# Spreading a gate's small operations through the step list, with new waits and another engine for the last store

**Profiler page.** One profiled execution on the slowest core, in us unless ns is written; L12 is line 12 of the kernel. 1 busy time (PEld: TensorE's weight loads), 2 busy tenths in 40 slices (PEclk: granted clock), 3 DMA queues, 4 the chain that ended last, 5 costly groups with the idle time before them and its releaser, 6 DMA issues.

```text
span 811.2 us, 17368 instructions
## 1 busy us (share of the span) xinstructions
PE 722.7 (89%) x6320; PEld 670.6 (83%) x6320; DVE 476.6 (59%) x1181; ACT 297.8 (37%) x773; POOL 170.7 (21%) x247
## 2 busy tenths in 40 slices
PE   4778898999998888899999869899999988889994
PEld 4657787999998777899898868799899977789994
DVE  4965775466563587447565468636666458744221
ACT  1124685222112388421211349722212238842110
POOL 5975754100000014400000002411000000440000
PEclk9999999999999999999999989999999989999998
DMA  9995000032623200003435300001442120000000
GB/s 140 165 285 114 1 1 2 1 59 42 98 41 70 72 1 2 1 1 69 70 63 77 100 1 1 1 1 38 63 75 24 31 69 1 2 1 1 20 20 20
DMA packets 119677, 37.44 MB, mean 46 GB/s; under 512 B 114896, under 2 KB 114912, under 8 KB 119584
## 3 DMA queue, kind: packets, MB, share of 16 engines
q1 hardware_dynamic: 112288, 24.78, 19.5%
q0 software_dynamic: 4128, 11.03, 4.3%
q10 hardware_dynamic: 3168, 0.39, 0.5%
HBM read 25.17 MB, written 4.72 MB: 37 GB/s over the span
## 4 chain that ended last, share of the span: by engine, by line
PE 67%; DVE 10%; issue 8%; ACT 4%; POOL 3%; DVEq 0%; ACTq 0%; POOLq 0%
PE psum L1103 19%; PE psum L1117 18%; PE psum L1005 5%; PE psum L1008 3%; PE psum L1042 3%; PE psum L944 2%; PE psum L1078 2%; DVE x_all L707 2%; PE psum L960 2%; PE psum L924 2%; PE psum L1058 2%; ACT x_all L583 2%; PE psum L1025 1%; PE psum L1027 1%; DVE qk L707 1%
## 5 line engine op out<-in xcount | busy, mean ns | idle before, releaser
L1103 PE MATMUL psum<-qk,w 128*128 128x256 f32 x1296 | 184.4, 286 | 0.0
L1117 PE MATMUL psum<-w,qk 128*128 128x384 f32 x864 | 179.1, 344 | 3.4 <-ACT share L583 2.3
L1103 PEld LDWEIGHTS psum<-qk,w 128*128 128x128 f32 x1296 | 168.2, 188 | 3.0 <-issue 1.2
L1117 PEld LDWEIGHTS psum<-w,qk 128*128 128x128 f32 x864 | 145.0, 188 | 8.8 <-issue 4.3
L872 DVE SCALAR_TENSOR_TENSOR qk<-psum,qk 128x256 fp32r<-128x256 f32 x144 | 60.6, 421 | 145.3 <-ACT qk L668 144.9
L668 ACT ACTIVATE qk<-psum 128x256 fp32r<-128x256 f32 x144 | 55.2, 384 | 228.9 <-PE psum L1103 228.9
L707 DVE TENSOR_TENSOR x_all<-psum,x_all 128x512 fp32r<-128x512 f32 (+3 forms) x152 | 74.7, 509 | 30.5 <-ACT x_all L583 29.8
L583 ACT ACTIVATE x_all<-psum 128x512 fp32r<-128x512 f32 (+3 forms) x152 | 65.8, 455 | 44.5 <-PE psum L972 26.3
L707 DVE TENSOR_TENSOR qk<-psum,qk 64x384 fp32r<-64x384 f32 (+1 forms) x88 | 48.9, 555 | 54.6 <-ACT qk L583 53.5
L568 POOL DMA_DIRECT2D out_dram<-x_wide x24 | 13.2, 554 | 315.6 <-DVE x_wide L879 315.2
L628 ACT ACTIVATE px<-psum,nm 128x640 f32<-128x640 f32 (+2 forms) x96 | 61.0, 635 | 25.0 <-DVE nm L826 24.0
(11 more groups left out here) (123 smaller groups left out, 987.0 us busy)
## 6 DMA issues: line engine op xcount, KB each, us to landing
q_swap<-qk SPq DMA_DIRECT2D x32, 192.0 KB, 3.3
ld<-in_alpha_dram SPq DMA_DIRECT2D x24, 192.0 KB, 3.3
ld<-in_q_dram SPq DMA_DIRECT2D x24, 192.0 KB, 4.3
ld<-in_k_dram SPq DMA_DIRECT2D x24, 192.0 KB, 4.8
w_in<-in_moe_w_ch_dram POOLq DMA_DIRECT2D x6, 768.0 KB, 10.9
out_dram<-x_wide POOLq DMA_DIRECT2D x24, 192.0 KB, 2.3
ldv<-in_v_dram SPq DMA_DIRECT2D x22, 96.0 KB, 4.2
ldv<-in_v_dram SPq DMA_DIRECT2D x22, 64.0 KB, 3.5
```

The costliest lines, as they stand in the source:

```text
L1103: ins = mm(bank(B_UP[m % 2], MT), w1[:, wa, kt, f * P:(f + 1) * P], xnt[:, xa, kt, c0:c0 + MT], start=kt == 0 and wa == xa == HI, stop=kt ...
L1117: ins = mm(bank(B_ACC[t], DM), hid(m)[:, ha, t * P:(t + 1) * P], w2[:, wa, f, :], start=f == 0 and ha == wa == HI, stop=f == FT - 1 and wa ...
```

**Old kernel.**

| what | us |
| --- | --- |
| median of 3 runs | 812.0 |
| runs | 811.58 to 816.91 |
| the profiled execution | 813.22 |
| its span in the profile | 811.2 |
| TensorE matmul busy | 722.7 (89%) |
| VectorE busy | 476.6 (59%) |
| ScalarE busy | 297.8 (37%) |
| GpSimd busy | 170.7 (21%) |

**Computes.**

```python
# 1. linear attention with a decaying state
state = alpha[:, :, t, :, None] * state + einsum('bhd,bhe->bhde', k[:, :, t], v[:, :, t])
y[:, :, t] = einsum('bhd,bhde->bhe', q[:, :, t], state)
# 2. four softmax-attention experts of width 64, weighed by a top-2 gate
logits = x @ w_gate
topk = argpartition(-logits, 2)[..., :2]; w = softmax over the two chosen
for e in range(4):
    a = softmax(causal(scale * (x @ wq[e]) @ (x @ wk[e]).T))
    out += (w of e where e is chosen) * (a @ (x @ wv[e]) @ wo[e])
# 3. layer norm and a two-product block, with the input added
xn = (x - mean) / sqrt(var + 1e-6) * g_ln
out = x + relu(xn @ w_ch1) @ w_ch2          # 384 -> 1536 -> 384
```

**Modification.** The gate's 17 steps are put one by one between the steps that follow the last value projection: one before the first key projection, and one after each of the next steps. Of the six weight pieces, one instead of two follows the gate on GpSimd, and one each follows the first three weighings. Loads of alpha get semaphores of their own (`la0`, `la1`), so that the transposes of alpha, and with them the scans, wait for alpha only. The first two loads of v move from ScalarE's queue to SP's, behind the first loads of alpha, q and k. The last batch's rows are stored by SP. The second product (`down`) does the three matmuls of one sum and then those of the other, and counts each sum, so that VectorE adds the first while the second is under way. Two copies of raw weights on ScalarE move from behind chunk 2 to behind chunk 3 of the first linear attention.

```diff
-    for at, run in ((K_FROM + 1, range(GATE_EXP, GATE_STEPS + 1)), (K_FROM, range(GATE_EXP))):
-        at = MIXTURE.index(("project", at)) + 1
-        MIXTURE[at:at] = [("gate", i) for i in run]
+    at = MIXTURE.index(("project", K_FROM - 1)) + 1
+    for i in range(GATE_STEPS + 1):
+        MIXTURE.insert(at + 2 * i, ("gate", i))
...
                     sp.dma_start(ld[:, c % LX, n, :, 0:D], src[b, :, c * P:(c + 1) * P, :].rearrange("h p d -> p h d"))\
-                        .then_inc(s[f"ld{c % LX}"], 16)
+                        .then_inc(s[f"{'la' if n == LA else 'ld'}{c % LX}"], 16)
...
             for c in range(LX):
                 load_qka(0, c)
+            for c in range(2):
+                load_v(sp, 0, c)
...
+            for w in range(NC):
+                n = chunk_at(w)
+                sp.wait_ge(s["fin_done"], (B - 1) * NC + w + 2)
+                sp.dma_start(out[B - 1, n * P:(n + 1) * P, :], x1[:, n, :]).then_inc(s["out_last"], 16)
+            sp.wait_ge(s["out_last"], NC * 16)
...
-            pool.wait_ge(s["ld1"], 3 * 16)
+            pool.wait_ge(s["ld1"], 2 * 16)
...
-            later = {("gate", GATE_STEPS): (2, 3), ("weights", 0): (4,), ("weights", 1): (5,)}
+            later = {("gate", GATE_STEPS): (2,), ("weights", 0): (3,), ("weights", 1): (4,), ("weights", 2): (5,)}
...
+                if last:
+                    return
                 for w in range(NC):
                     n = chunk_at(w)
                     pool.wait_ge(s["fin_done"], b * NC + w + 2)
...
-            for c in range(2):
-                load_v(act, 0, c)
...
-                if (step, c) == ("y", 2):
+                if (step, c) == ("y", 3):
                     act.wait_ge(s["raw_scaled"], 1)
                     copy(wqk_s[:, 0, HI, :, :], raw_q).then_inc(s["raw_hi"], 1)
-                elif (step, c) == ("y", 3):
                     act.wait_ge(s["raw_k"], IN_RAW)
...
-                    dve.wait_ge(s["down_done"], b * MLPT + m + 1)
                     for t in range(2):
+                        dve.wait_ge(s["down_done"], 2 * (b * MLPT + m) + t + 1)
...
                 if step == "alpha":
-                    pe.wait_ge(s[f"ld{c % LX}"], (b * (NC // LX) + c // LX + 1) * 3 * 16)
+                    pe.wait_ge(s[f"la{c % LX}"], (b * (NC // LX) + c // LX + 1) * 16)
...
                 elif step == "qk":
+                    pe.wait_ge(s[f"ld{c % LX}"], (b * (NC // LX) + c // LX + 1) * 2 * 16)
...
-                    for ha, wa in PARTS:
-                        for t in range(2):
+                    for t in range(2):
+                        for ha, wa in PARTS:
                             ins = mm(bank(B_ACC[t], DM), hid(m)[:, ha, t * P:(t + 1) * P], w2[:, wa, f, :],
                                      start=f == 0 and ha == wa == HI, stop=f == FT - 1 and wa == LO)
-                    ins.then_inc(s["down_done"], 1)
+                        ins.then_inc(s["down_done"], 1)
```

More of the change, by code:

```diff
@@ L174, in build_program @@
             MIXTURE.append(("weights", n // 4))
-    for at, run in ((K_FROM + 1, range(GATE_EXP, GATE_STEPS + 1)), (K_FROM, range(GATE_EXP))):
-        at = MIXTURE.index(("project", at)) + 1
-        MIXTURE[at:at] = [("gate", i) for i in run]
+    at = MIXTURE.index(("project", K_FROM - 1)) + 1
+    for i in range(GATE_STEPS + 1):
+        MIXTURE.insert(at + 2 * i, ("gate", i))
+    assert ("weights", 0) in MIXTURE[at + 2 * GATE_STEPS + 1:]
     TAIL = NORM
@@ L327, in tiles @@
             return psum[:, n, 0:KD * P].rearrange("p (k t) -> p k t", k=KD)
-        names = """ld0 ld1 q_swapped ldv0 ldv1 ldv2 w1_in w2_in g_in out_dma x1_free pads_set consts_set raw_q raw_k raw_v raw_gate raw_o raw_scaled raw_hi raw_split
+        names = """la0 la1 ld0 ld1 q_swapped ldv0 ldv1 ldv2 w1_in w2_in g_in out_dma out_last x1_free pads_set consts_set raw_q raw_k raw_v raw_gate raw_o raw_scaled raw_hi raw_split
             w_scaled w_hi w_split aT_done qT_done kT_done prod_done scan_done end_done end_kept kq_done knT_done kn_done sc_done sc_masked
@@ L666, in mlp @@
                     if m >= HR:
-                        act.wait_ge(s["down_done"], b * MLPT + m - HR + 1)
+                        act.wait_ge(s["down_done"], 2 * (b * MLPT + m - HR + 1))
                     a.activation(hid(m)[:, HI, :], bank(B_UP[m % 2], MT), ACT.Relu).then_inc(s["hid_hi"], 1)
-            for c in range(2):
-                load_v(act, 0, c)
             for step, c in LINEAR_ALONE:
                 linear(step, c, 0, ALONE)
-                if (step, c) == ("y", 2):
+                if (step, c) == ("y", 3):
                     act.wait_ge(s["raw_scaled"], 1)
                     copy(wqk_s[:, 0, HI, :, :], raw_q).then_inc(s["raw_hi"], 1)
-                elif (step, c) == ("y", 3):
                     act.wait_ge(s["raw_k"], IN_RAW)
```

**Forecast.** Where the change acts, it took a latency chain, not TensorE's work, to bound the kernel. 812.0 less 9.2 (2.3 per batch, gate), 1.0 (end) and 1.5 (scans' start) gave 800.3 us, range 795 to 807.

**Outcome.** Faster: a run takes 3.1% less time than it did.

The changed kernel takes 787.69 us, the median of 4 runs (783.06 to 791.75), beside 811.79 us for the kernel before. The ratio is 0.9687, with a 95% interval of 0.9613 to 0.9762: 3.1% faster, 24.1 us by the medians. The profiled execution took 783.06 us, with a span of 781.2 us against 811.2 us. The four runs follow the granted clock of TensorE: 783.06 and 784.87 us at a mean of 0.989, 790.52 and 791.75 us at 0.982 and 0.983. So the profiled execution is the quickest of its kernel, and a difference of a few us between two profiles can be clock alone.

What follows compares the result with a forecast made beforehand.

Steps and rivals of the forecast that it cites:

- 3.3 us per batch for the earlier start: Projections to scores: with gate's operations apart, the scores start near 77.8 us instead of 81.08, 3.3 us earlier.
- two other terms for gate: Per batch: about 1 us more gained without the gap before the scores; 1.7 and perhaps 0.3 us back among first tiles.
- what the operations give back: First tiles: about nine gate operations cost 1.7 us, the exponential's round trip between VectorE and ScalarE perhaps 0.3 us, per batch.
- the clock behind the idle time: Scores to first turning: matmuls run at about half speed after the idle time; without the gap about 1 us more gained.
- the end: After the last sums: first sum starts half a us earlier, the store saves something of 3 us before the closing operation: 1 us.
- The start: Kernel start: scans that wait for alpha alone give about 1.5 us once, an estimate without a row.
- reason for no gain: First tiles: VectorE hands on every inserted operation, the exponential delays softmax over a us per batch: 811 us; within 1%: 0.26.

**Why the forecast had the direction but half of the size.**

**The main cause: the scores no longer wait for gate.** Before, TensorE stood idle for 3.9 us in each batch between projections and scores, because VectorE ran twelve gate operations in a row and ScalarE's copy of the second key projection stood behind gate's exponential. Spread singly, the operations leave 0.8 us of idle time in batch 0, and the scores start 3.2 to 3.4 us earlier per batch. With gate put back in its two runs, the changed kernel took 803.29 us instead of 787.69, and its scores waited 16.0 us over the four batches again; with gate spread and nothing of the rest of the change, the kernel before took 796.94 us. So 14 to 17 of the 24 us are gate's. In both, GpSimd's pieces of weight preparation went along with gate and were not tried by themselves; they belong to batch 0 alone, while the earlier start is the same in all four batches. The forecast had this mechanism, and its 3.3 us per batch for the earlier start was right; by its two other terms for gate it came to 9.2 us in all, too little by 5 to 8 us.

**It is the spreading that pays, not the move alone.** With all 17 operations in one run behind the last key projection, the kernel before took 808.0 us, 4 us less than unchanged: the scores started early, but TensorE then stood idle for 3.06 us among the first tiles, with ScalarE's exponential behind VectorE's run as before. The forecast did not separate the two.

**Term mis-sized: what the operations give back.** The forecast charged 2.0 us per batch, nine operations at full length and a round trip for the exponential, on the ground that VectorE has little idle time among the first tiles. In the traced batches without a low clock among the tiles (the stretch from the first transposes of exponentials to the last), these took 43.2 to 43.3 us with gate spread instead of 42.6 to 42.8: about 0.6 us. Nine operations did fall there, as forecast, 1.55 us at their own length; VectorE, idle for 8.1 of 42.6 us before, was busy for 1.2 us more, and half of that fell where it had been waiting. Idle time of 0.3 to 0.5 us in front of an operation, such as VectorE's subtractions among the first tiles have it before the change, looks negligible in a list, but it holds one such operation.

**Term mis-sized: the clock behind the idle time.** The forecast put 1 us per batch on it. The stretch from the scores' start to the first transposes of exponentials shrank by 1.6, 1.6, 2.4 and 2.3 us, from a mean granted clock of 0.68 to 0.77 in batches 1 to 3 to 1.00; 7.8 us in all. The second run of five gate operations, which stood in that stretch too, seems to have no part in it: in the eight batches with the wait, of the kernel before and with gate put back, each us at the low clock made the stretch 0.45 to 0.47 us longer than the 5.7 us without the wait, whether it held 3.3 or 5.8 us of it, and nothing is left over for the run. Of the two levels, 1.2 and 2.4 GHz, TensorE had the lower one for part of this stretch, from within 3.9 us without a matmul or from soon behind them, in every batch of the kernel before and again with gate put back, and in none of the kernels with gate spread. The Trainium skill, "TensorE: Matmul & The Clock Gate", section "What's actually happening", calls the lower level the default state that activity lifts; the traces agree in this stretch, where the level fell around the idle time of 3.9 us and stayed full without it. Part of this gain is lost again: in three of the four batches of the profiled execution a low stretch came later, among the tiles, and where the kernel before had none there, in batches 1 and 3, the tiles took 1.7 and 1.2 us more, gate's 0.6 us included.

**The step that failed most: the end, 1.0 us forecast and 8.0 measured.** The forecast took GpSimd's closing addition, at 804.06 us, for the end and counted what lies between the last sums and it. But the addition was over at 804.25 us and the span ended at 811.2 us: 7 us that no row of busy time fills. Nearly all of them are GpSimd's closing drain, whose record takes 6.6 us. With the last rows stored by SP, the drain begins at 722.92 us, with GpSimd's last work, and is over long before the end. With the store alone put back on GpSimd, the span ended 9.8 us after the last sum instead of 2.3, a cost of 7.5 us (by the medians 5.8 us, 793.51 against 787.69 us). It is not the transfer that makes the drain long: with SP storing and a single addition of 0.19 us left to GpSimd at the end, the drain took 6.1 us. The Trainium skill, "VectorE: DVE Perf Modes", section "The DRAIN you can't avoid", gives about 12 ns for the drains that the runtime adds before and after a program, on all engines; GpSimd's closing drain of 6.1 to 6.6 us stands in the traces under a line of kernel.py, so it need not be one of those. The remaining half us is the first of the two sums, which no longer waits for the second's matmuls; the summing order was not tried by itself.

**The start, about right.** The forecast gave 1.5 us without a row. The first scan starts at 5.55 us instead of 9.85, and 2.0 us of that lead is left at the first projection. In the seven traces the first projection starts at 59.2 to 60.2 us without this part of the change and at 56.9 to 58.4 us with it. Where the rest of the scan's lead goes, and which of the alpha semaphore and v's move to SP's queue brings it, was not tried.

With the measured terms the sum comes out as near as they are known: 811.8 less 14 to 17 for gate, 7.5 for the last store and its drain and 2.0 for the start is 785 to 788 us, beside 787.7 measured. The forecast of 800.3 us missed by 12.6 us; 7 us of that are the end's and 5 to 8 us gate's, so neither step alone explains it. The forecast's reason for no gain, that VectorE would hand on every operation, asked for operations that meet no idle time, and the 0.6 us show that they do.

**What to carry to other kernels.**

Small operations that one engine runs in a row in front of shared work can cost their whole run, and hold up whatever is queued behind them on a second engine; the same operations, one between each two steps of a list that all engines walk, cost little here (17 operations of about 0.2 us: 808.0 us as one run after the projections, 796.9 us singly). Before pricing the end of a kernel, subtract the last listed instruction's end from the span: a remainder of 7 us is a term of its own, and the engine with the long closing drain should have its last work early. Price a stretch behind an idle time at the clock granted there, since removing the wait gives back the slow matmuls too.

**What was not expected of the hardware.**

- GpSimd's closing drain took 6.1 to 6.6 us in every kernel traced, after transfers and after a single addition alike, and also 97 us after it had issued its last transfer. It went on for 5.9 to 6.4 us behind the end of GpSimd's last instruction. In the kernel before, VectorE's took 1.1 us, ScalarE's 0.4 us and TensorE's weight side 2.3 us, but each of these takes in its engine's last work and ends within 0.1 us of it; SP's in the changed kernel took 0.007 us. What GpSimd's waits for, no run shows.
- The time of the changed kernel has a spread of 8.7 us (783.06 to 791.75) that goes with TensorE's granted clock, 0.989 against 0.982 and 0.983. The low stretches come at other places from execution to execution, and in the kernels with gate spread several fell late among the tiles, where TensorE is often idle for short times. What sets them off there was not tried.
